# Attention and two MLPs on one core: q and k requested in front of v, pairs 0 and 1 projected in fp32 from the loaded tiles

### What does this kernel compute?

```python
def phi(x):
    proj = np.einsum('bhsd,df->bhsf', x, w_phi)
    proj = proj - np.max(np.abs(proj), axis=-1, keepdims=True)
    return np.concatenate([np.exp(proj), np.exp(-proj)], axis=-1)
q_p, k_p = phi(q), phi(k)
kv = np.einsum('bhsf,bhsd->bhfd', k_p, v)
z = np.sum(k_p, axis=2)
num = np.einsum('bhsf,bhfd->bhsd', q_p, kv)
den = np.einsum('bhsf,bhf->bhs', q_p, z)[..., None] + 1e-06
x = heads_side_by_side(num / den)

u = x + real(fft(fft(x, axis=1), axis=2))             # first MLP block
x = u + maximum(layernorm(u) @ w_ch1, 0) @ w_ch2
x = x + maximum(layernorm(x) * g_ln @ w2_ch1, 0) @ w2_ch2   # second
```

### Which lines change?

Pairs 0 and 1 are projected in plain fp32 straight from the raw tiles, with a plain block-diagonal copy of the weight that ScalarE makes ahead of its rounding; the splits of q and k of these pairs are gone. The first q units wait only for the two large parts of the load, and the small third part has a semaphore of its own. The warm-up is 10 fp32 products of a zeroed tile, begun once VectorE has zeroed it, instead of 16 transposes of the identity matrix. In SyncE's queue q and k of pair g+2 are asked for in front of v of pair g, where v of pair g came in front of q and k of pair g+1 for the most part; pair 2's load waits for pair 0's five units. In slot 15 ScalarE's second copy of transposed q moves ahead of the extra row's copy and the second sine copy.

```diff
-WARM = 16
+WARM = 10
@@
     def pe_warm(count):
+        zeros = kv[:, :, :, :].rearrange("p a f c -> p (a f c)")[:, 0:P]
         for _ in range(count):
-            nc.tensor.transpose(psT[:, 0:P], ident[:, :], ident[:, :])
+            nc.tensor.matmul(psT[:, 0:P], zeros, zeros, start=True, stop=True)
@@
-    def pe_first_unit(pe, u):
...
-    def pe_first_unit_low(pe, u):
...
+    def pe_plain_unit(pe, g, u):
+
+        unit_free(pe, g, u)
+        dst, raw_ = unit_bank(g, u), raw_qk(g)
+        if g:
+            pe.wait_ge(s_qk[1], 48)
+        elif u < 2:
+            pe.wait_ge(s_first[0], 32)
+        else:
+            pe.wait_ge(s_first[1], 32)
+            pe.wait_ge(s_first_tail, 32)
+        if u == 2:
+            for w in range(2):
+                last = nc.tensor.matmul(dst[:, FEAT * w:FEAT * (w + 1)], raw_[:, w, MT * P:QW], wphi[:, :],
+                                        start=True, stop=True)
+        else:
+            w, t0 = (0, 2 * u) if u < 2 else (1, 2 * (u - 3))
+            for t in range(2):
+                last = nc.tensor.matmul(dst[:, 2 * FEAT * t:2 * FEAT * (t + 1)],
+                                        raw_[:, w, P * (t0 + t):P * (t0 + t + 1)], wbd_plain[:, :],
+                                        start=True, stop=True)
         last.then_inc(unit_done, 1)
 
     def pe_unit(pe, g, u):
-        pe.wait_ge(qk_hi, 2 * g + (1 if u < 2 else 2))
-        pe.wait_ge(qk_lo, 2 * g + (1 if u < 2 else 2))
+        if g < 2:
+            pe_plain_unit(pe, g, u)
+            return
+        pe.wait_ge(qk_hi, 2 * (g - 2) + (1 if u < 2 else 2))
+        pe.wait_ge(qk_lo, 2 * (g - 2) + (1 if u < 2 else 2))
@@
     def sp_qk(sp, g):
         if g == 1:
             sp.wait_ge(s_zero2, 1)
-        else:
-            need(sp, qk_lo, 2 * g if g > 2 else 2)
-            need(sp, qk_hi, 2 * g if g > 2 else 2)
+        elif g == 2:
+            sp.wait_ge(unit_done, 5)
+        else:
+            sp.wait_ge(qk_lo, 2 * (g - 2))
+            sp.wait_ge(qk_hi, 2 * (g - 2))
@@ act_slot
+        act_q_copy_out(act, l, 1)
+        if g == PAIRS - 1:
             act_exrow(act, *f_)
             act_q_copy(act, b_, 1)
-        act_q_copy_out(act, l, 1)
@@ SyncE
             for g in range(1, PAIRS):
-                if 1 < g < PAIRS - 1:
-                    sp_qk(sp, g + 1)
+                if g < PAIRS - 2:
+                    sp_qk(sp, g + 2)
                 sp_v(sp, g)
@@ GpSimd
             nc.gpsimd.memset(rawqk[:, :, MT * P:QW], 0.0).then_inc(s_zero, 1)
+            nc.gpsimd.memset(wbd_plain[:, :], 0.0).then_inc(s_plain_zero, 1)
...
-            pool.wait_ge(qk_lo, 1)
-            split_lo(pool, nc.gpsimd, 0, (1,))
@@ ScalarE
             act.wait_ge(s_const, 32)
+            act.wait_ge(s_plain_zero, 1)
+            for a in range(2):
+                rows = slice(D * a, D * (a + 1))
+                last = nc.scalar.copy(wbd_plain[rows, FEAT * a:FEAT * (a + 1)], wphi[rows, :])
+            last.then_inc(s_w_plain, 1)
...
-            act_first_hi(act, 0)
             nc.scalar.copy(wst["hi"][:, :], wphi[:, :]).then_inc(s_w0, 1)
-            act_first_hi(act, 1)
-            act_split_qk(act, 1)
             act_exp(act, 0, "q")
@@ VectorE
+            nc.vector.memset(kv[:, :, :, :], 0.0).then_inc(s_warm, 1)
             nc.vector.memset(vt[:, :, :, :], 0.0).then_inc(s_ones, 1)
...
-            split_lo(dve, nc.vector, 0, (0,))
@@ TensorE
+            pe.wait_ge(s_warm, 1)
+            pe_warm(WARM)
             pe.wait_ge(s_id, 2)
-            pe_warm(WARM)
-            pe.wait_ge(s_w0, 1)
-            pe.wait_ge(s_w0_lo, 1)
+            pe.wait_ge(s_w_plain, 1)
             pe_slot(pe, 0)
```

More of the change, by code:

```diff
@@ L116, in program @@
     raw_second, o = at("rawqk_second", [P, 2, QW], F32, o)
+    wbd_plain, o = at("wbd_plain", [P, 2 * FEAT], F32, o)
     o = KEEP
@@ L255, in program @@
     qk_hi, qk_lo = sem("qk_hi"), sem("qk_lo")
+    s_first_tail, s_w_plain, s_warm = sem("first_tails_loaded"), sem("w_phi_blocks"), sem("warm_zeros_ready")
+    s_plain_zero = sem("w_phi_blocks_zeroed")
     s_first, s_zero2, s_w0_lo = [sem("first_q_loaded"), sem("first_k_loaded")], sem("second_zeros_ready"), sem("w_phi_lo")
@@ L325, in pe_warm @@
     def pe_warm(count):
+        zeros = kv[:, :, :, :].rearrange("p a f c -> p (a f c)")[:, 0:P]
         for _ in range(count):
-            nc.tensor.transpose(psT[:, 0:P], ident[:, :], ident[:, :])
-    def pe_first_unit(pe, u):
-        pe.wait_ge(qk_hi, 1)
-        dst = unit_bank(0, u)
-        for y in ("hi", "lo"):
-            for t in range(2):
-                nc.tensor.matmul(dst[:, 2 * FEAT * t:2 * FEAT * (t + 1)],
-                                 sqk["hi"][0][:, 0, P * (2 * u + t):P * (2 * u + t + 1)], wbd[y][:, :],
-                                 start=y == "hi" and t == 0, stop=False, skip_group_check=True)
@@ L430, in raw_qk @@
         return raw_second if g == 1 else rawqk
-    def act_first_hi(act, w):
-        act.wait_ge(s_first[w], 48)
-        nc.scalar.copy(sqk["hi"][0][:, w, :], rawqk[:, w, :]).then_inc(qk_hi, 1)
     def act_split_qk(act, g):
@@ L446, in split_lo @@
         for w in parts:
-            eng.wait_ge(qk_hi, 2 * g + w + 1)
+            eng.wait_ge(qk_hi, 2 * (g - 2) + w + 1)
             unit.tensor_tensor(sqk["lo"][g % 2][:, w, :], raw_qk(g)[:, w, :], f32(sqk["hi"][g % 2][:, w, :]),
@@ L561, in load_first @@
                 eng.wait_ge(s_zero, 1)
-            eng.dma_start(rawqk[rows, w, dst], qkT[0][rows, w, cols]).then_inc(s_first[w], 16)
+            eng.dma_start(rawqk[rows, w, dst], qkT[0][rows, w, cols])\
+                .then_inc(s_first_tail if k_ == 2 else s_first[w], 16)
     def sp_qk(sp, g):
@@ L874, in pe_slot @@
         if g == 0:
[L875 to L878, removed]
+            for u in range(5):
+                pe_unit(pe, g, u)
+            return
+        if g == 2:
             pe.wait_ge(s_w0, 2)
             pe.wait_ge(s_w0_lo, 2)
-            for u in range(2, 5):
-                pe_unit(pe, g, u)
-            return
         for u in range(3):
@@ L1382, in act_w1_hi @@
                 act.wait_ge(unit_done, 5 * (PAIRS - 1))
-                act.wait_ge(qk_lo, 2 * PAIRS)
+                act.wait_ge(qk_lo, 2 * (PAIRS - 2))
             if g == 1:
@@ L1739, in _ @@
                     pool_w1_sums(pool, 1)
-                if g == 0:
-                    pool.wait_ge(qk_lo, 2)
-                    split_lo(pool, nc.gpsimd, 1)
                 pool_slot(pool, g)
```

### What does the profiler show before the change?

One profiled execution on the slowest core, in us unless ns is written; L12 is line 12 of the kernel. 1 busy time (PEld: TensorE's weight loads), 2 busy tenths in 40 slices (PEclk: granted clock), 3 DMA queues, 4 the chain that ended last, 5 costly groups with the idle time before them and its releaser, 6 DMA issues.

```text
span 1017.9 us, 17119 instructions
## 1 busy us (share of the span) xinstructions
PE 1007.9 (99%) x6028; PEld 934.7 (92%) x6028; DVE 655.5 (64%) x1156; ACT 591.6 (58%) x1036; POOL 368.8 (36%) x364
## 2 busy tenths in 40 slices
PE   8999999999999999999999999999999999999998
PEld 8999999999998999999999999989989999999997
DVE  5576777788975658556585556756568455674443
ACT  6666576586565555555556566566665566644341
POOL 5622443345054325134442244341363332721210
PEclk9999999999999999999999999999999999999999
DMA  6233122220252322332232322323315323232102
GB/s 158 60 91 91 36 71 53 55 48 12 69 144 79 94 73 68 100 85 71 74 91 76 104 67 75 98 62 94 100 46 156 86 71 102 63 124 84 62 1 62
DMA packets 101314, 80.32 MB, mean 79 GB/s; under 512 B 56944, under 2 KB 81776, under 8 KB 101232
## 3 DMA queue, kind: packets, MB, share of 16 engines
q1 hardware_dynamic: 100992, 78.91, 28.0%
q10 hardware_dynamic: 240, 0.33, 0.1%
HBM read 66.10 MB, written 4.72 MB: 70 GB/s over the span
## 4 chain that ended last, share of the span: by engine, by line
PE 94%; ACT 2%; DMA 1%; SPq 1%; DVE 1%; issue 1%; POOL 0%; DVEq 0%; ACTq 0%; POOLq 0%
PE bank L1186 38%; PE bank L1163 34%; PE bank L407 6%; PE bank L420 4%; PE bank L365 3%; PE bank L390 3%; PE bank L661 2%; PE bank L681 2%; DMA rawqk<-qkT 1%; PE bank L359 1%; PE bank L425 1%; SPq L571 0%; SPq L581 0%; ACT qk_hi L442 0%; DVE xall L548 0%
## 5 line engine op out<-in xcount | busy, mean ns | idle before, releaser
L1186 PE MATMUL bank<-w2op,hid 128*128 128x512 f32 x1728 | 423.2, 390 | 0.0
L1186 PEld LDWEIGHTS bank<-w2op,hid 128*128 128x128 f32 x1728 | 321.6, 188 | 53.4 <-issue 0.3
L1163 PE MATMUL bank<-x_T,w1op 128*128 128x384 f32 x1152 | 208.0, 335 | 0.0
L1163 PEld LDWEIGHTS bank<-x_T,w1op 128*128 128x128 f32 x1152 | 201.1, 188 | 3.9
L1163 PE MATMUL bank<-x_B,w1op 128*128 128x384 f32 x864 | 173.5, 336 | 0.0
L1163 PEld LDWEIGHTS bank<-x_B,w1op 128*128 128x128 f32 x864 | 154.4, 188 | 11.4
L1358 POOL TENSOR_TENSOR w_sums<-st_w 128x256 f32<-128x256 f32 x48 | 49.5, 1031 | 225.0 <-DVE w1op L1394 225.0
L1474 DVE SCALAR_TENSOR_TENSOR hid<-part_s,hid 128x384 fp32r<-128x384 f32 x141 | 98.1, 722 | 37.7 <-ACT hid L1470 37.6
L1326 POOL TENSOR_TENSOR x_sums<-xraw 128x256 f32<-128x256 f32 x30 | 22.3, 765 | 194.4 <-ACT xraw L1278 124.3
L1415 DVE TENSOR_TENSOR w2op<-st_w,w2op 128x1024 fp32r<-128x1024 f32 x48 | 62.7, 1307 | 45.9 <-ACT w2op L1411 45.9
L1470 ACT ACTIVATE hid<-part_s 128x384 fp32r<-128x384 f32 x141 | 73.3, 524 | 31.1 <-DVE part_s L1444 31.1
(11 more groups left out here) (181 smaller groups left out, 1613.9 us busy)
## 6 DMA issues: line engine op xcount, KB each, us to landing
st_w<-w1a SPq DMA_DIRECT2D x24, 512.0 KB, 3.5
st_w<-w2a SPq DMA_DIRECT2D x24, 512.0 KB, 3.8
st_w<-w1b SPq DMA_DIRECT2D x24, 512.0 KB, 3.5
st_w<-w2b SPq DMA_DIRECT2D x24, 512.0 KB, 3.7
v<-v SPq DMA_DIRECT2D x16, 256.0 KB, 3.2
out<-xall SPq DMA_DIRECT2D x16, 256.0 KB, 2.1
rawqk<-qkT SPq DMA_DIRECT2D x14, 288.0 KB, 4.1
rawqk<-qkT SPq DMA_DIRECT2D x14, 256.0 KB, 3.7
```

The costliest lines, as they stand in the source:

```text
L1163: last = nc.tensor.matmul(dst, w1op[g % 2][:, a, W1OP.index(w), c, :], xop[x][:, b, c, :], start=name in ("M2", "M1", "M7") and k_ == 0, s ...
L1186: last = nc.tensor.matmul(acc[t0 + t][:, :], hid[name, g % 2][:, x, P * t:P * (t + 1)], w2op[g % 2][:, y, j, :], start=first and k_ == 0, ...
```

### How long did it take before?

| | |
|---|---|
| median of 3 runs | 1019.16 us (1019.1 to 1019.36) |
| profiled execution | 1019.89 us, span 1017.9 us |
| TensorE (PE) busy | 1007.9 us, 99% |
| VectorE (DVE) busy | 655.5 us, 64% |
| ScalarE (ACT) busy | 591.6 us, 58% |
| GpSimd (POOL) busy | 368.8 us, 36% |
| granted TensorE clock, whole span | 1.00 |
| projections, of the chain that ended last | L365 3%, L359 1% |

### What happened to the run time?

Run time stayed within half a per cent, down by 0.22%.

The changed kernel takes 1017.0 us (median of 17 runs, 1016.14 to 1018.44) against 1019.32 us for the kernel before (17 runs, 1018.85 to 1019.85): a ratio of 0.9978, 95% interval 0.9972 to 0.9985, or 2.3 us less. The profiled execution took 1017.59 us, with a span of 1015.8 us against 1017.9. Both profiled executions are some 0.6 us slower than the medians (1019.89 and 1017.59 us), and there is one trace of each kernel, so a step of some tenths of a us between two traces can belong to the executions and not to the change.

A forecast was written before the change was run, and what follows sets the result against it. TensorE, busy for 99% of the span, was taken to bound the kernel; gains of 1.4 + 1.1 + 0.6 = 3.1 us gave a forecast of 1016.1 us, range 1014.9 to 1017.6.

The forecast's parts named there:

- The start: Start of the kernel, pairs 0 and 1: using the loaded tile directly in fp32 lets VectorE begin earlier, 1.4 us gained.
- the 5.6 and 6.9 of the forecast: Start of the kernel: first fp32 unit can start near 5.6 us, VectorE's maxima near 6.9 instead of 8.29.
- The clock did rise sooner: Warm-up: it begins about 1.3 us earlier, so TensorE's faster clock should come earlier too.
- The fp32 cost: Projections of pairs 0 and 1: a 256-column fp32 product about 0.44 us, against 0.35 for three fp32r products.
- The earlier request of q and k: SyncE's load order: asking for q and k before v removes two TensorE waits for copies of transposed q, 1.1 us.
- the four waits: Attention stage after the start: TensorE waits four times, 2.2 us, for ScalarE's copies of transposed q.
- Slot 15's copy: Slot 15: TensorE waits 0.75 us for a copy standing behind two others; perhaps 0.6 us goes.
- time saved early stays saved: Whole kernel: later slots follow each other without a gap, so time saved early is kept.
- The strongest way to a slower end: v held behind q and k's request; TensorE stalls some 0.2 us in each of 13 slots, about 1021.5 us; slower 0.04.

### Why was the prediction right, and where its terms were wrong?

The forecast was 1016.1 us, from 3.1 us of gain: 1.4 at the start, 1.1 from asking for q and k earlier, 0.6 from slot 15's copy. Measured were 1017.0 us, 2.3 us less than before. That the total came so near is partly luck, as two errors stood against each other: TensorE's work up to its last product gained 4.05 us, more than forecast, and 2 us were lost after it. Without that loss (the changed kernel with 32 waits that hold nothing up, 1015.55 us against 1019.68) the gain is 4.1 us. By the times of kernels that have one part alone the parts are worth 1.3, 1.6 and 0.7 us, 3.6 in sum, where 3.1 were forecast.

**The main cause of the gain is what was forecast: TensorE, busy for 99% of the span, lost its waits in the attention stage, and what it won there it kept.** The same product starts 0.96 us earlier at the first k-times-v product, 3.1 us earlier in slot 14 and 4.06 us earlier in slot 15, and the last product of the kernel, 766 us later, still starts 4.05 us earlier.

**The start: 1.4 us forecast, 0.96 in the trace, 1.3 in the times** (the fp32 start with 32 idle waits took 1018.15 us against 1019.44). The mechanism was right. The first fp32 unit began at 5.62 us and VectorE's first maximum at 7.07, close to the 5.6 and 6.9 of the forecast, but the 5.6 is right by luck. The forecast took it for the landing of q at 5.65 us. That is the landing of q's small third part, for which the first units no longer wait; what they did wait for was the end of the warm-up's ten products. Without a warm-up the first unit began on q's landing at 4.87 us:

```profile
4.87 3.75 PE L352 MATMUL bank<-wbd_plain,rawqk 128*128 128x256 f32 x8 [4.87 <-DMA rawqk<-qkT]
```

The step that failed was to carry the gain of the first unit through the chain. In the kernel before, the low products finished both units together, and the two maxima ran back to back from 8.29 us. In the changed kernel the second unit was done 0.86 us after the first, the second maximum could start only at 7.93, 0.97 us earlier than before, and VectorE's chain went on from there. The clock did rise sooner, at 6.4 us instead of 7.2, but two of the eight instructions of these units were still paced at 1.2 GHz. This moment scatters from trace to trace, 5.3 to 7.4 us in six kernels with the same warm-up of ten products, and with it the first k-times-v product, 14.8 to 15.8 us. The Trainium skill (TensorE: Matmul & The Clock Gate, section "Part 1: The HAM clock gate") says that the number of slow products differs from run to run for the same kernel. The traces agree: in these kernels, whose first instructions are the same, none to four of the eight instructions of the first two units were slow. Without any warm-up that product came at 16.5 us, so the warm-up is worth 1.2 us. The fp32 cost was estimated rightly: 0.43 us for a 256-column product at the fast clock against 0.44 forecast.

**The earlier request of q and k: forecast 1.1 us, 1.6 in the times, 2.05 in the trace.** With the new order of requests alone the kernel took 1017.6 us against 1019.2, and the start times of TensorE's products moved by 0.91, 0.60 and 0.54 us in slots 2, 3 and 10. The trace overstates it: the wait of 0.39 us in slot 3 is in the profiled execution of the kernel before, and in none of the four other traces with the old order of requests (0.05 us or less; in three of them the four transposes behind it still took 0.2 us longer, which makes 0.2 us and not 0.6). The waits of slots 2 and 10 are in all five, 0.5 to 0.8 and 0.2 to 0.3 us long. Two things were missed. The forecast gave this part two of the four waits, those of slots 2 and 3, and it removed three, the third being 0.3 us in slot 10, where the chain of the kernel before also ran from the q and k load to the split and then to the copy. And the row of waits states less than a wait costs. The chain that ended last in the kernel before, around the first of them:

```profile
28.98 1.35 ACT qk_hi L442 x2
30.33 0.49 ACT qfT L519
30.82 0.04 issue
30.87 0.66 PE bank L390 x4
31.53 1.29 PE bank L407 x12
```

and the same four transposes in the changed kernel, which did not wait:

```profile
29.22 0.44 PE bank L400 x4
29.66 1.29 PE bank L417 x12
```

After a wait the four transposes take 0.66 us in the chain, without one 0.44: the idle time is 0.70 us, the cost 0.92. The 0.66 us stand behind each of the four waits of this trace. Three of 0.7, 0.4 and 0.3 us cost 0.91, 0.60 and 0.54 us, and that of 0.75 in slot 15 costs 0.94.

**Slot 15's copy: forecast 0.6 us, 0.94 in the trace.** The wait was gone as a whole and not in part, and 0.2 us beyond it. The move alone gave a step of 0.92 us and no new wait. In the times it is 0.7 us (1018.5 against 1019.21), ratio 0.9995 with an interval of 0.9986 to 1.0004, too small to be told from the times alone.

**The end: not forecast, 2.0 us lost.** The forecast's sentence that time saved early stays saved fails after the last product. The change removed 32 records from TensorE's program, from 13,057 to 13,025 (a record is one line of TensorE's trace: a product, a weight load or a wait). Its instructions are loaded in pieces of 16 KB, one for every 256 records on average, and the last piece now moved while the last store of the output did. The last 20 packets of the store then trickled out at 4% of the 16 DMA engines, no more than one engine's pace; that they stood behind the piece on its engine is argued, as the trace does not name the engines. SyncE waited 3.7 us for that store instead of 1.7. Records alone show it. With 32 waits added to the changed kernel that hold nothing up, it took 1015.55 us instead of 1017.0, and the wait was 1.8 us. With 224 such records added to the kernel before it took 1021.7 us instead of 1019.7, and the wait was 4.0 us. The fp32 start alone took 1019.9 us, no better than before, and 1018.2 with the 32 records. In all four kernels with the long end the last piece moved 1.4 to 1.5 us after the start of the last product; in the other eight it had moved 6 us or more before it.

The strongest way to a slower end, v held behind the request for q and k, did not come: no wait for v appears in the changed kernel.

What stays open is the exact moment of the piece. When it began to move, one of TensorE's records was still to come in the four kernels with the long end (13,025 records, and 13,281, which is 256 more), and 59 to 228 in the others; between two pieces lie 166 to 350 records. By TensorE's pace near the end, some 9 records per us, 32 records are some 3.6 us, but the last piece moved by 8.2 us against the last product, from 6.8 us before its start to 1.4 after; and with 13,057 records it came 6.2 to 6.8 us before it in three kernels and 10.5 us in two. The wider scatter of the changed kernel's times (2.3 us from lowest to highest, 1.0 before) fits a piece that now and then hits the last store less fully, and also the scatter of the clock's rise at the start; neither was tested.

### What carries over to other kernels?

In a kernel that one engine bounds, compare when the same instruction starts in both traces, from the first stage to the last: the steps show where each part gains, below what the times can tell, and also what is lost again behind the last product. Look at a second trace before a step is given a price: here one wait of 0.4 us was in one execution alone. Count the waits of the bounding engine for more than their idle time, here 0.2 us each on top. And when an edit changes the number of instructions of a long program, look at what the instruction queue moves during the last store; a few satisfied waits can shift it, at no cost that these runs show, and here they were worth 1.5 to 2 us, more than the fp32 start.

### What did the runs show of the hardware?

- TensorE's instructions arrive in DMA packets of 16 KB, one per 256 records on average (50, 51 and 52 packets for 12,986, 13,057 and 13,281 records), between the data packets of the core. A packet took 0.9 to 1.8 us. During the last store it delayed the landing by about 2 us (from 1.7 to between 3.4 and 4.0 us of waiting, in four kernels).
- A satisfied wait costs TensorE nothing that can be measured here: with 96 of them the last product started 4.59 us early, with 32 4.47, and with 224 in the kernel before 0.45. An added wait need not make the program longer: 32 in front of one product added no record, 32 in front of another added 32.
- After a wait of TensorE the next four transposes of 128 columns take 0.66 us instead of 0.44.
- The clock of TensorE rose from 1.2 to 2.4 GHz 4.1 to 6.2 us after the first product of the same warm-up, in six executions of kernels with the same first instructions, and 5.9 us after the first product without a warm-up. As the first fp32 products are paced by it, the same start differs by 1 us from one execution to the next (first k-times-v product at 14.8 to 15.8 us).
